# Squaring inside the PSUM bank in the first layer, and w_out placed 16 bytes further in the second

**Profile.** The page is one execution under the profiler, slowest core; times in us unless marked ns, Lnnn a source line. Parts: engine busy times, 40 slices in busy tenths (PEclk is TensorE's granted clock), DMA queues, the critical chain, the costliest instruction groups (busy, mean ns, idle before and its releaser), DMA issues.

```text
span 939.1 us, 16459 instructions
## 1 busy us (share of the span) xinstructions
PE 923.2 (98%) x7079; PEld 790.0 (84%) x7079; DVE 383.7 (41%) x566; ACT 289.4 (31%) x501; POOL 127.3 (14%) x124
## 2 busy tenths in 40 slices
PE   8999999999999999999999999999999999999997
PEld 6777888888888888888888888888888888888887
DVE  7787745544554544435653222322222222222222
ACT  3434333333332333335552222222222222222211
POOL 7255332222322231000000000000000000000000
PEclk9999999999999999999999999999999999999999
DMA  9946343303034031004240002002002002000001
GB/s 155 178 92 135 70 127 52 68 34 69 21 83 69 1 68 52 1 19 143 89 131 1 1 1 68 1 0 68 1 1 68 1 1 59 10 0 19 16 1 34
DMA packets 106167, 47.08 MB, mean 50 GB/s; under 512 B 78317, under 2 KB 104558, under 8 KB 106094
## 3 DMA queue, kind: packets, MB, share of 16 engines
q1 hardware_dynamic: 99200, 41.11, 19.5%
q10 hardware_dynamic: 6894, 4.92, 2.3%
HBM read 32.25 MB, written 9.44 MB: 44 GB/s over the span
## 4 chain that ended last, share of the span: by engine, by line
PE 93%; SPq 2%; DVE 2%; issue 1%; ACT 0%; DMA 0%; ACTq 0%; DVEq 0%
PE banks L769 10%; PE banks L771 10%; PE banks L770 10%; PE banks L655 7%; PE banks L656 7%; PE banks L659 7%; PE banks L639 7%; PE banks L641 7%; PE banks L640 7%; PE banks L784 5%; PE banks L787 5%; PE banks L783 5%; PE banks L518 2%; PE banks L564 1%; PE banks L577 1%; PE banks L548 1%
## 5 line engine op out<-in xcount | busy, mean ns | idle before, releaser
L1166 DVE TENSOR_TENSOR g_raw<-banks,g_raw 128x512 f32<-128x512 f32 x72 | 49.7, 690 | 279.4 <-PE banks L771 279.4
L770 PE MATMUL banks<-xT,weights 128*128 128x512 f32 x360 | 140.0, 389 | 0.0
L771 PE MATMUL banks<-xT,weights 128*128 128x512 f32 x360 | 140.0, 389 | 0.0
L769 PE MATMUL banks<-xT,weights 128*128 128x512 f32 x360 | 140.0, 389 | 0.0
L1075 DVE TENSOR_TENSOR g_lo<-g_raw,g_hi 128x512 fp32r<-128x512 f32 x96 | 72.2, 752 | 116.7 <-ACT g_hi L828 116.6
L655 PE MATMUL banks<-g_hi,weights 128*128 128x512 f32 x288 | 116.2, 403 | 0.0
L639 PE MATMUL banks<-xT,weights 128*128 128x512 f32 x288 | 112.7, 391 | 1.0 <-DVE xT L1080 0.7
L656 PE MATMUL banks<-g_hi,weights 128*128 128x512 f32 x288 | 112.3, 390 | 0.0
L641 PE MATMUL banks<-xT,weights 128*128 128x512 f32 x288 | 112.2, 390 | 0.0
L640 PE MATMUL banks<-xT,weights 128*128 128x512 f32 x288 | 112.1, 389 | 0.0
L828 ACT ACTIVATE g_hi<-g_raw 128x512 fp32r<-128x512 f32 x96 | 60.7, 633 | 158.9 <-PE banks L659 133.1
(11 more groups left out here) (118 smaller groups left out, 1251.7 us busy)
## 6 DMA issues: line engine op xcount, KB each, us to landing
rkv<-in_v SPq DMA_DIRECT2D x24, 192.0 KB, 4.4
x_dram<-x SPq DMA_DIRECT2D x6, 768.0 KB, 3.7
xT<-x_dram SPq DMA_DIRECT2D x6, 768.0 KB, 5.7
result<-x SPq DMA_DIRECT2D x20, 192.0 KB, 2.9
xT<-y_pad SPq DMA_DIRECT2D x22, 144.0 KB, 2.7
stage<-in_moe_w_out SPq DMA_DIRECT2D x16, 192.0 KB, 3.3
rkv<-in_k SPq DMA_DIRECT2D x12, 192.0 KB, 3.6
rkv<-in_k SPq DMA_DIRECT2D x24, 96.0 KB, 3.5
```

The lines of the kernel that those rows point to most:

```text
L769: nc.tensor.matmul(dst, hi, xT[:, q, HI, kt, :], start=(kt == 0), stop=False)
L770: nc.tensor.matmul(dst, hi, xT[:, q, LO, kt, :], start=False, stop=False)
L771: last = nc.tensor.matmul(dst, lo, xT[:, q, HI, kt, :], start=False, stop=(kt == KT - 1))
```

**Old kernel.**

| | before |
|---|---|
| median of 3 | 940.21 us |
| profiled execution | 940.8 us, span 939.1 us |
| TensorE (PE) busy | 923.2 us, 98% of the span |
| weight loads (PEld) busy | 790.0 us, 84% |
| VectorE (DVE) busy | 383.7 us, 41% |
| ScalarE (ACT) busy | 289.4 us, 31% |
| GpSimd (POOL) busy | 127.3 us, 14% |
| chain that ended last | PE 93% |
| granted TensorE clock | 1.00 in every stretch from 60 us to 930 us |

**Computes.**

```python
def _moe_ref(x, w_in, w_out):            # w_in 384 x 2048, w_out 2048 x 384
    r = np.maximum(x @ w_in, 0.0)
    g = r * r
    return g @ w_out

def _moe2_ref(x, w_a, w_b, w_out):       # w_a, w_b 384 x 1536, w_out 1536 x 384
    return (x @ w_a) * (x @ w_b) @ w_out

def reference(...):
    x = attention(r, k, v, w, u)         # to (3072, 384)
    x = _moe_ref(x, **moe)
    return _moe2_ref(x, **moe2)
```

**Change tried.** In the first layer VectorE writes the square back to the PSUM bank of the product (one factor from the bank, the other from `g_raw`), and both parts are taken from the bank. The bank is thus in use until `g_lo` is made, and `up`, the scores beside and the first steps of the second layer wait for that; the relu of two steps on waits only for the square. In the second layer `w_out` begins at 4*384+120 words, 480 bytes after a multiple of 512.

```diff
-    AB2, OUT2, TILE2 = 2 * DM, 4 * DM + 116, 6 * DM + P
+    AB2, OUT2, TILE2 = 2 * DM, 4 * DM + 120, 6 * DM + P
...
                 if e + 1 < ALL:
-                    pe.wait_ge(h_read, s + 2)
+                    pe.wait_ge(g_lo_done, s + 2)
                     score(e + 1)
...
-                after(pe, h_read, n * N1 + f - 1)
+                after(pe, g_lo_done, n * N1 + f - 1)
...
                 for i in range(2):
-                    pe.wait_ge((h_read, g_done)[i], s - 1)
+                    pe.wait_ge((g_lo_done if s < STEPS1 + 2 else h_read, g_done)[i], s - 1)
...
             def read_relu(n, f):
                 s = n * N1 + f
                 act.wait_ge(up_done, s + 1)
-                after(act, g_lo_done, s - 1)
+                after(act, g_done, s - 1)
                 nc.scalar.activation(g_raw[:, f % 2, :], hid[f % 2][:, :], ACT.Relu).then_inc(h_read, 1)
 
             def square_hi(n, f):
                 s = n * N1 + f
                 act.wait_ge(g_done, s + 1)
                 after(act, down_done, s - 1)
-                nc.scalar.activation(g_hi[:, f % 2, :], g_raw[:, f % 2, :], ACT.Copy).then_inc(g_hi_done, 1)
+                nc.scalar.activation(g_hi[:, f % 2, :], hid[f % 2][:, :], ACT.Copy).then_inc(g_hi_done, 1)
...
             def square(n, f):
                 dve.wait_ge(h_read, n * N1 + f + 1)
-                nc.vector.tensor_tensor(g_raw[:, f % 2, :], g_raw[:, f % 2, :], g_raw[:, f % 2, :],
+                nc.vector.tensor_tensor(hid[f % 2][:, :], hid[f % 2][:, :], g_raw[:, f % 2, :],
                                         ALU.mult).then_inc(g_done, 1)
 
             def square_lo(n, f):
                 dve.wait_ge(g_hi_done, n * N1 + f + 1)
-                nc.vector.tensor_tensor(g_lo[:, f % 2, :], g_raw[:, f % 2, :],
+                nc.vector.tensor_tensor(g_lo[:, f % 2, :], hid[f % 2][:, :],
                                         g_hi[:, f % 2, :].bitcast(F32), ALU.subtract).then_inc(g_lo_done, 1)
```

**Predicted.** The prediction took TensorE to bound both layers and summed 940.2 - 0.6 (second layer, w_out's place) - 0.3 (first layer, shorter VectorE instructions) = 939.3 us, with a range of 936.9 to 941.3 us.

**Outcome.** The edit saved 0.58% of the run time.

The changed kernel takes 935.38 us (median of 5, 934.05 to 935.46) where the kernel before takes 940.38 us beside it (940.16 to 941.08): ratio 0.9942, 95% interval 0.9927 to 0.9956. It is 5.0 us faster, and the time lies under the forecast's range.

What follows compares the result with a forecast made beforehand.

Steps and rivals of the forecast that it cites:

- What bounds the kernel: Both layers: TensorE, busy 98% of the span at full clock, so only matmul distance or its waits can change the time.
- 864 x 3.3 ns = 2.9 us: Second layer: the most w_out's place could give back, from 16.7 against 13.3 ns beside the columns of a matmul.
- a fifth of it, 0.6 us: Second layer: the gain counted for w_out's new place, out of 2.9 us, as 16 bytes might change nothing.
- the forecast's 0.3 us for the first layer: First layer: the gain counted on TensorE's path from the shorter VectorE instructions, out of 17 us of VectorE time.
- the way it could have gone worse: Second layer: w_out's new distance from g makes streamed read and weight load collide; slower had a chance of 0.14.
- That case of 943 us: Second layer: the collision at 20 ns instead of 16.7 ns beside the columns, 864 x 3.3 ns more, giving 943 us.
- nearly all of it off the path: First layer: most of the 17 us by which VectorE shortens would not shorten TensorE's time; 0.3 us counted.
- the shorter instructions: First layer: square (814 ns) and low part (752 ns) come nearer 690 ns from PSUM, shortening VectorE by 17 us.
- in only a few places: First layer: where TensorE waited for VectorE, such as the 1.00 us for kT.
- no new wait: First layer: the bank is held longer, but no `up` would wait for it, as slack remains.
- 1.75 us of slack: First layer: time from the slow low part's end at 100.65 us to the `up` needing its bank at 102.40 us.

**Why the prediction was wrong.**

**The outcome in short.** The kernel became 5.0 us faster. Of these, 2.3 us come from w_out's new place, which lets the 864 matmuls of 384 columns follow each other in 173.9 instead of 176.7 ns on average. The other 2.7 us (by themselves 3.1 us with the whole change of the first layer, and 3.5 us with the square's alone) come from the square of the first layer, which with one factor in PSUM is no longer stretched beside GpSimd and so no longer delays the VectorE work that TensorE waits for.

**What bounds the kernel: right.** The forecast had TensorE as the bound, movable only through the distance of its matmuls or its waits. All of the gain is of these two kinds: 2.3 us of distance in the second layer, and in the first layer waits for VectorE.

**Second layer: mechanism right, size wrong.** The forecast compared 512 with 384 columns, found 3.3 ns more overhead for the latter, put 864 x 3.3 ns = 2.9 us as the most that the place could give, and then counted a fifth of it, 0.6 us. Measured were 2.32 us in the trace with the 16 bytes moved alone (1.8 us between the medians of whole executions) and 2.33 us in the changed kernel, four fifths of the ceiling: the matmuls of 384 columns gave back 2.5 us, and those of 512 columns took 0.2 us of that. This miss alone would have left the time inside the range: with 2.3 us for the place and the forecast's 0.3 us for the first layer the sum is 937.6 us, above the range's lower end of 936.9 us. The fifth was a chance taken for a size. It would have been better to forecast two cases, 0 and nearly 3 us, than one that never occurs.

**Second layer: the way it could have gone worse was real, but not as put.** The forecast feared a collision of the streamed w_out with the loading of `g_hi` and `g_lo`. With these two moved so that w_out lay as near to them as in the changed kernel, but at its old place, steps 5 to 12 of a block kept their pace, and with them moved the 16 bytes still gave 2.26 us. It is the place of w_out and not its distance from `g_hi` and `g_lo`. A slower place does exist: it costs 1.9 us, where the forecast feared 2.9 us. That case of 943 us lay outside the forecast's own range, which ended at 941.3 us. Places 448 and 464 after a multiple of 512 are equally slow (446.27 and 446.24 us for the layer), 480 is fast (443.92 us), and the multiple itself is slower than all (448.11 us); the traces of 448 and of the multiple are of one execution each. Why is open.

The Trainium skill, page "SBUF — State Buffer", section "SBUF: two separate sides", says that TensorE's ports to SBUF never wait on anyone. No run here tests this against another engine. What the runs do show is that TensorE's pace depends on where its own operands lie, by up to 4.2 us in this layer (448.11 against 443.92 us).

**First layer: the step that failed is "nearly all of it off the path".** The forecast had the shorter instructions right: the square fell from 814 to 697 ns, the low part from 752 to 692 ns, 17 us of VectorE's time. But it counted 0.3 us of gain, since TensorE waited for VectorE "in only a few places". Those few places were 1.5 us for masked scores, twice 1.0 us and once 0.5 us for the scaled kT and rT, and 0.2 us for weights, 4.2 us between 33 and 115 us, and ahead of each stood VectorE instructions in the queue that ran beside GpSimd and took longer than elsewhere: at the first, a low part of 1.70 us, a weight split of 1.76 us and a square of 1.50 us, one behind the other. TensorE's waits are short and few because VectorE was almost in time; so a shortening of its queue there comes back as TensorE's time until the wait is gone. From the sixth `up` of the first block to the seventeenth the changed kernel gained 4.7 us on the kernel before, and from there to the end of the layer nothing, although GpSimd and VectorE still ran side by side up to 350 us.

**First layer: which instruction.** With only the square taking one factor from the bank, and the parts made from SBUF as before, the kernel took 936.80 us against 940.32 us, as much as the whole change of the first layer gives (with all of that layer's change and w_out at its old place it was 937.21 us). In that kernel the longest of 96 squares took 692 ns, before 1503 ns; the longest low part still took 1590 ns. So the square alone is enough for the net gain. A relu that waits for the low part as before cost nothing (937.53 us), so the relu's earlier start is not the cause.

That an instruction of VectorE with two operands in SBUF is slowed beside GpSimd while one with a PSUM operand is not is seen in the traces: in the changed kernel, both taking an operand from the bank, the longest square took 700 ns and the longest low part 694 ns, where the kernel before had 1503 and 1819 ns. Before, 18 squares and 20 low parts took over 750 ns, and each of them ran at the same time as a GpSimd instruction; none that ran without one took more than 694 ns. The Trainium skill, page "SBUF — State Buffer", section "Who interferes with whom", says that a VectorE instruction with two SBUF inputs contends with a GpSimd instruction that reads SBUF. The trace agrees, with 1503 against 700 ns.

**First layer: "no new wait" was wrong.** The forecast looked at one slow low part, found 1.75 us of slack before the `up` that needs the bank, and took that for the worst case. Even there VectorE held TensorE up, by another way: the split of the weights that this `up` needs came behind the slow low part and ended 0.06 us before the `up` began, as the timeline of before has it.

```profile
100.57 1.77 DVE L342 TENSOR_TENSOR weights<-stage,weights 128x768 fp32r<-128x768 f32 x1
...
102.40 0.50 PE L639 MATMUL banks<-xT,weights 128*128 128x512 f32 x1
```

In the changed kernel this `up` starts 0.23 us behind the matmul ahead of it, where it took 0.53 us. And the forecast looked near the end of the block. The worst place is the start, where the third `up` follows at once and nothing stands between: there TensorE waited 0.94 us for the low part in the changed kernel and 1.92 us with the first layer's change alone, in an execution whose weights landed later. In the kernel with only the square on the bank that `up` came 0.01 us from its old time. The low part from the bank thus takes 1.1 us more off the later waits in the changed kernel (4.7 us gained there against 3.6 us with only the square on the bank) and costs 1.1 us at the start; with the first layer's change alone it was 1.6 us against 2.1 us. In net it brings nothing: the medians, 937.21 and 936.80 us, lie within each other's interval.

**What to carry to other kernels.**

Look at the longest instruction of a group and not only at its mean: here a median of 691 ns with a longest of 1503 ns marked instructions that ran beside another engine, and a factor taken from a PSUM bank that was still there avoided it. Move the instruction that stands before a wait of the bounding engine, and weigh what a further one gives against how much longer it holds the bank. When an engine waits seldom and briefly for another, add up those waits before calling the other's time off the path. And in a kernel bound by matmuls, compare the distance of starts of each shape: what a shape has beside its columns can depend on where the streamed operand lies, and here only trying places told which were good.

**What the runs showed that was not expected.**

- Sixteen bytes in the place of the streamed operand change a matmul of 384 columns from 176.7 to 173.9 ns, start to start, and did so with the loaded operand at either of the two places tried.
- A place of w_out at a multiple of 512 bytes slowed the matmuls of 512 columns in the second layer, which read other operands: 4.13 instead of 4.08 us for eighteen of them. With `late_weights` 512 bytes and `g_hi` and `g_lo` 496 bytes further on, the eighteen that load from `late_weights` lay 233.0 instead of 226.6 ns apart. The rule behind both is open.
- With the relu held back, a wait of 1.96 us on TensorE near the start was followed by four microseconds at a granted clock of 0.57, which cost 1.7 us more. A wait of 1.92 us at the same place, with the first layer's change alone, and one of 0.94 us in the changed kernel left the clock at 1.00. What decides between them is open.
- The view puts a wait down to one releaser. TensorE's waits for kT, and those called "issue" beside them, all ended 0.21 to 0.22 us behind rT, which VectorE makes after kT.
